# Streaming 40 columns instead of 128 in a recurrence's bf16 rounds, and 104 instead of 128 in its state update

## What was changed

The bf16 operands `x_b` and `z_b` lose their padding: they hold 2 heads x 40 columns for each pair, in place of 4 slots x 64. A bf16 round still has 8 matmuls with 128 x 128 weights, but each streams only its own head's 40 columns and writes those 40 columns of the bank; before, each streamed 128 columns, of which the other head's slot was zeros. The fp32 round keeps its form. The state's update takes the first 104 columns of both operands of a pair in place of 128. The padding of `x_b` and `z_b` is no longer zeroed at the start.

```diff
-        x_b = chunk_sb("x_b", [P, PAIRS, 4, HP], BF16)
-        z_b = chunk_sb("z_b", [P, PAIRS, 4, HP], BF16)
+        x_b = chunk_sb("x_b", [P, PAIRS, 2, D], BF16)
+        z_b = chunk_sb("z_b", [P, PAIRS, 2, D], BF16)
...
-                nc.scalar.activation(filled(x_b), pz.rearrange("p (i q d) -> p i q d", i=PAIRS, q=2)[:, :, :, 0:D],
+                nc.scalar.activation(x_b[:], pz.rearrange("p (i q d) -> p i q d", i=PAIRS, q=2)[:, :, :, 0:D],
...
-            for tile in (x_b, z_b, zz, zf):
+            for tile in (zz, zf):
...
+            def heads_of(tile, p):
+
+                return slots(tile, p)[:, 0:PR]
...
+            def rough_by_head(bank, weights, vectors):
+
+                for p in range(PAIRS):
+                    for q in range(2):
+                        at = p * P + q * HP
+                        ins = nc.tensor.matmul(bank[:, at:at + D], weights[:, p, q, :], vectors[:, p, q, :],
+                                               start=(p == 0 and q == 0), stop=(p == PAIRS - 1 and q == 1),
+                                               skip_group_check=True)
+                return ins
...
-                by_head(pu, n_b, x_b, first=True, last=True).then_inc(c_zj, 1)
+                rough_by_head(pu, n_b, x_b).then_inc(c_zj, 1)
...
-                round_of(n_b, z_b)
+                rough_by_head(pz, n_b, z_b).then_inc(c_zj, 1)
...
-                round_of(n_t, zz)
+                by_head(pz, n_t, zz, first=True, last=True).then_inc(c_zj, 1)
                 if not last:
                     for p in range(PAIRS):
-                        nc.tensor.matmul(of_pair(pu, p), slots(kt[:, buf], p), slots(vp[:, buf], p),
+                        nc.tensor.matmul(of_pair(pu, p)[0:PR, 0:PR], heads_of(kt[:, buf], p), heads_of(vp[:, buf], p),
                                          start=(p == 0), stop=False, skip_group_check=True)
...
-                round_of(n_b, z_b)
+                rough_by_head(pz, n_b, z_b).then_inc(c_zj, 1)
...
-                        ins = nc.tensor.matmul(of_pair(pu, p), slots(bt[:, buf], p), slots(zf, p),
+                        ins = nc.tensor.matmul(of_pair(pu, p)[0:PR, 0:PR], heads_of(bt[:, buf], p), heads_of(zf, p),
                                                start=False, stop=(p == PAIRS - 1), skip_group_check=True)
...
-            pe.wait_ge(c_zero, 8)
+            pe.wait_ge(c_zero, 4)
...
-                nc.vector.tensor_tensor(filled(z_b), x_pairs, zps_first, ALU.subtract).then_inc(c_za, 1)
+                nc.vector.tensor_tensor(z_b[:], x_pairs, zps_first, ALU.subtract).then_inc(c_za, 1)
...
-                nc.vector.tensor_tensor(filled(z_b), z_new, filled(zz), ALU.subtract).then_inc(c_za, 1)
+                nc.vector.tensor_tensor(z_b[:], z_new, filled(zz), ALU.subtract).then_inc(c_za, 1)
```

More of the change, by code:

```diff
@@ L1178, in state_by_rows @@
                 ins.then_inc(c_tj, 1)
-            def round_of(n, z):
-                by_head(pz, n, z, first=True, last=True).then_inc(c_zj, 1)
             def octet(tj, g, bb, following, last):
```

## What the kernel has to compute

```python
for t in range(S):                                   # S = 768, D = 40
    y[:, :, t] = einsum('bhd,bhde->bhe', rt, state)
    Sa = einsum('bhde,bhe->bhd', state, at)
    state_decay = state * wt[:, :, None, :] - einsum('bhd,bhe->bhde', Sa, bt)
    state = state_decay + einsum('bhd,bhe->bhde', vt, kt)
x = _moe_ref(x=y as (3072, 320), ...)                # 8 experts, d_ff 1024
return _moe2_ref(x=x, ...)                           # d_ff 2048
```

## Where the time went without the edit

| what | value |
|---|---|
| time, median of 3 runs | 2183.41 us (2181.37 to 2184.15) |
| time of the profiled execution | 2183.02 us |
| its span | 2181.1 us |
| PE busy | 2153.5 us (99%) |
| PE weight load busy | 1949.5 us (89%) |
| VectorE busy | 1351.0 us (62%) |
| ScalarE busy | 805.5 us (37%) |
| GpSimd busy | 408.8 us (19%) |
| 100 to 400 us, mean granted clock of TensorE | 1.00 of full speed |
| share of PE in the chain that ended last | 97% |

### One profiled run, no edit

How to read it: one execution, slowest core, us unless ns; L and a number is a source line. 1 busy time by engine, 2 the same in 40 slices (tenths; PEclk the granted TensorE clock), 3 DMA queues, 4 the chain that set the end, 5 groups by cost and what they waited for, 6 DMA issues and landing times.

```text
span 2181.1 us, 35774 instructions
## 1 busy us (share of the span) xinstructions
PE 2153.5 (99%) x14644; PEld 1949.5 (89%) x14644; DVE 1351.0 (62%) x2429; ACT 805.5 (37%) x1423; POOL 408.8 (19%) x376
## 2 busy tenths in 40 slices
PE   8999999989999999999999999999999999999999
PEld 7999999878898899999999999998999998999898
DVE  6777777754357655555555555555555566666665
ACT  3433333333223343343343343343333333433333
POOL 4433333311143111111111121121121110110100
PEclk9999999999999999999999999999999999999999
DMA  6333333330101000000000000000000001000001
GB/s 103 65 59 65 64 58 59 63 95 30 47 20 47 27 1 27 27 1 27 27 1 27 27 1 27 25 3 27 17 12 27 6 21 28 1 28 27 1 18 55
DMA packets 193780, 70.49 MB, mean 32 GB/s; under 512 B 153424, under 2 KB 189776, under 8 KB 193616
## 3 DMA queue, kind: packets, MB, share of 16 engines
q1 hardware_dynamic: 193616, 68.19, 14.0%
HBM read 60.31 MB, written 7.86 MB: 31 GB/s over the span
## 4 chain that ended last, share of the span: by engine, by line
PE 97%; DVE 1%; ACT 0%; POOL 0%; issue 0%; DMA 0%; SPq 0%; DVEq 0%; ACTq 0%; POOLq 0%
PE up L1391 19%; PE up L1350 12%; PE yps L1448 9%; PE yps L1449 9%; PE yps L1450 9%; PE up L1398 7%; PE misc L1166 5%; PE yps L1367 4%; PE yps L1365 4%; PE yps L1366 4%; PE yps L1125 3%; PE up L1140 2%; PE up L1098 2%; PE up L1125 1%; PE up L1148 1%; PE misc L1159 1%
## 5 line engine op out<-in xcount | busy, mean ns | idle before, releaser
L1905 DVE SCALAR_TENSOR_TENSOR tok<-yps,prob,tok 128x320 f32<-128x320 f32 x672 | 343.2, 547 | 134.8 <-PE yps L1450 134.6
L1448 PE MATMUL yps<-w2h,hh 128*128 128x320 f32 x1344 | 415.0, 309 | 0.6 <-DVE hl L1888 0.4
L1450 PE MATMUL yps<-w2h,hl 128*128 128x320 f32 x1344 | 415.2, 309 | 0.0
L1449 PE MATMUL yps<-w2l,hh 128*128 128x320 f32 x1344 | 415.1, 309 | 0.0
L892 ACT ACTIVATE up<-up 128x512 f32<-128x512 f32 x252 | 146.7, 582 | 397.0 <-PE up L1391 395.4
L1448 PEld LDWEIGHTS yps<-w2h,hh 128*128 128x128 f32 x1344 | 252.6, 188 | 22.3 <-DVE hl L1888 1.5
L1449 PEld LDWEIGHTS yps<-w2l,hh 128*128 128x128 f32 x1344 | 252.3, 188 | 10.5
L1450 PEld LDWEIGHTS yps<-w2h,hl 128*128 128x128 f32 x1344 | 252.4, 188 | 0.0
L696 POOL TENSOR_TENSOR w1l<-w1l_raw,w1h 128x768 fp32r<-128x768 f32 x68 | 103.0, 1515 | 613.0 <-ACT w1h L801 613.0
L1888 DVE SCALAR_TENSOR_TENSOR hl<-up,hh 128x512 fp32r<-128x512 f32 x168 | 115.5, 688 | 161.3 <-ACT hh L904 161.3
L1888 DVE SCALAR_TENSOR_TENSOR hl<-hl_raw,hh 128x512 fp32r<-128x512 f32 x168 | 117.3, 698 | 147.2 <-ACT hh L904 147.2
(11 more groups left out here) (233 smaller groups left out, 4216.5 us busy)
## 6 DMA issues: line engine op xcount, KB each, us to landing
w2l_raw<-in_moe_w SPq DMA_DIRECT2D x16, 640.0 KB, 5.6
w1l_raw<-in_moe_w SPq DMA_DIRECT2D x32, 256.0 KB, 3.0
xr_raw<-x_dram SPq DMA_DIRECT2D x12, 512.0 KB, 4.0
w1l_raw<-in_moe_w SPq DMA_DIRECT2D x32, 128.0 KB, 3.5
wp<-in_w SPq DMA_DIRECT2D x24, 160.0 KB, 3.1
rp<-in_r SPq DMA_DIRECT2D x24, 160.0 KB, 3.1
vp<-in_v SPq DMA_DIRECT2D x48, 80.0 KB, 3.1
raw<-in_a SPq DMA_DIRECT2D x24, 160.0 KB, 3.6
```

Of the source, the lines that this page charges most:

```text
L1448: nc.tensor.matmul(o, hh[:, tile, c], wh, start=first, stop=False)
L1449: nc.tensor.matmul(o, hh[:, tile, c], wl, start=False, stop=False)
L1450: ins = nc.tensor.matmul(o, hl[:, tile, c], wh, start=False, stop=last)
L1905: nc.vector.scalar_tensor_tensor(out=acc, in0=yps[:, s, 0:DM], scalar=prob_of(blk * NSUB + s, e), in1=acc, op0=ALU.mult, op1=ALU.add).then ...
```

## Measured

Run time went down by 0.76%.

The changed kernel takes 2165.93 us (median of 6 runs, 2165.25 to 2167.54) against 2182.90 us before (6 runs): ratio 0.9924, 95% interval 0.9914 to 0.9935, 17.0 us less.

What follows compares the result with a forecast made beforehand. TensorE was taken to set the pace in the recurrence, with two data-gated places per octet. Rounds 16.7 us plus updates 1 us gave 17.7 us off 2183.4, so 2165.7 us, range 2160 to 2175.

Steps and rivals of the forecast that it cites:

- The sum: Whole kernel: 16.7 us from the rounds plus 1 us from the updates, 17.7 us off 2183.4.
- The rounds' term: Three bf16 rounds per octet, 128 to 40 streamed columns: 0.23 us a round, 0.70 an octet, 16.7 us in 24.
- reason for the price: bf16 rounds: weight load sets what is left; bf16 load 38 ns shorter than fp32's, so 25 to 35 ns a matmul.
- The rival: Loading 128 weight columns holds rounds at 59 ns; only updates' 1 us left, about 2184 us; within 0.2% 0.06, slower 0.01.
- the prediction's subtraction of 38 ns: bf16 rounds: 61 ns per fp32-load matmul, bf16 load 38 ns shorter, so 25 to 35 ns estimated, say 30.
- only 1 us of it as gain: State's two updates: 6.7 us less work in 20 octets, mostly turned into waiting; 0.05 us an octet counted, 1 us.

## Looking back

### Why the prediction was right

**The sum held: 17.7 us off was forecast, 17.0 us came.** The main cause is that three bf16 rounds per octet stream 40 columns in place of 128, which takes one of their matmuls from 56 to 25 ns. With the rounds changed alone the kernel took 16.8 us less (2166.38 against 2183.22 us); with the state's update changed alone 0.9 us less, whose interval holds zero.

**The rounds' term was right, in part by luck.** The prediction took a matmul from 59 to 30 ns, so 0.23 us a round and 0.70 us an octet, 16.7 us in 24. From the start of one matmul to the next it was 56 ns before and 25 ns after: both prices were too high, their difference nearly right, and 8 x (56 - 25) = 0.25 us a round would be 0.74 us an octet. But with the rounds changed alone an octet took 18.12 to 18.13 us in place of 18.83 to 18.84, 0.71 us less. Most of what is missing lies in the transposes behind two of the rounds, of which the prediction said nothing: their second matmul starts 0.124 us behind the first in place of 0.095, and 0.133 us in place of 0.109 (medians of the octets from 100 to 400 us), 0.05 us an octet in all. That the small errors cancel is luck. In either kernel this second matmul starts 0.15 to 0.16 us behind the start of the group's first weight load, so a shorter bf16 matmul ahead of it seems to hide less of that load; no run tried it.

**Its reason for the price was half shown.** It said that after the cut the weight load sets what is left, and took the load's speed from the records: 98 ns for 128 bf16 columns against 136 ns for 128 fp32 columns. That such a load is quick was right and carried the sum: in extra blocks of matmuls, a full bf16 load with 40 streamed columns cost 25 ns, a load of only 96 columns 45 ns. The rival, by which the load of 128 columns holds the rounds at 59 ns, was right to be taken seriously, since 96 weight columns show that a slower load sets a higher price, though 45 ns and not 59. But that at 128 weight columns the load and not something else makes the 25 ns is not shown. If a shorter load record gave as much shorter a spacing, as the prediction's subtraction of 38 ns assumes, 29 ns would have taken the spacing from 45 down to 16 ns, and it stopped at 25. A fixed least distance between matmuls would fit that. But the two need not go one for one: the fp32 transposes with a record of 136 ns and 8 columns went at 62 ns, 11 ns of record and 17 ns of spacing above the 96 bf16 columns. So it stays open.

The Trainium skill, TensorE: Matmul & The Clock Gate, section "Weight-path perf modes — Fast Weight Load (FWL) and DoubleRow", has the quick load for non-fp32 weights of exactly 128 columns; the 45 ns at 96 columns against 25 at 128 agree. The same page, section "Wait — 56ns, not 53.3ns?", states that start to start never drops below about 25 ns; the 25 ns at both 16 and 40 streamed columns agree.

**The updates' shorter matmuls turned into waiting, as forecast.** The work did shrink: each group of four matmuls (eight instructions) fell from 0.89 to 0.73 us, 2 x 0.16 x 20 octets = 6.4 us of matmul time. The prediction counted only 1 us of it as gain, since the work behind either group was started by data and not by TensorE: the last round by `z_b`, which VectorE writes in the second of two operations of 0.49 us, and the dots (the dot products on `sa_t`) by `sa_t`, which ScalarE writes as the last of three copies. Stretches of one octet, from the chain of waits, show where each half went:

| stretch of one octet, us | before | updates alone | rounds alone | both |
|---|---|---|---|---|
| end of the fp32 round to end of the last bf16 round | 1.73 | 1.72 | 1.48 | 1.48 |
| from there to the end of the dots on `sa_t` | 3.30 | 3.27 | 3.33 | 3.29 |
| whole octet | 18.84 | 18.79 | 18.13 | 18.10 |

In the first row only the rounds count, although the update's 0.16 us lies in that stretch too; in the second nothing counts but 0.03 to 0.04 us. The lost time stands in the trace as two waits of the weight load. Ahead of the last round the load stood still for 0.06 us before and for 0.22 to 0.23 us with the shorter updates, with or without the rounds' change: the whole 0.16 us. Ahead of the dots it was 0.12 and 0.23 us, and the 0.04 us that an octet did gain is the room that was left there: the load of the dots started 0.09 us behind the last write of `sa_t` before, and 0.05 us behind it after. 0.04 us in 20 octets is 0.8 us, and the updates alone measured 0.9.

**The rounds kept their gain for the same reason.** The data-gated work is measured from a round's end, so a shorter round moves VectorE's subtraction, ScalarE's copies and their waits along with it. What lies between a round and the data-gated work is free to shrink only down to the length of the other engine's chain.

### What to carry to other kernels

Before counting a shorter matmul as time, look at what starts the next group: if its weight load begins within 0.1 us of another engine's last write, what is cut between the start of that engine's work and the load becomes waiting, while what is cut ahead of the *start* of that engine's work is gained. Padding columns in small bf16 matmuls cost 0.41 ns each, down to about 55 columns, where the 25 ns that a matmul takes at least are reached (an estimate, worked out from 35.5 ns, the mean at 80 columns, and 0.41 ns a column; nothing between 40 and 80 was run); below that nothing is won by narrower operands. Do not trim bf16 weights from 128 to 96 columns to save time: it cost 20 ns a matmul here.

### What the runs showed of the hardware

- 16 and 40 streamed columns cost the same, 25 ns from start to start, with 128 bf16 weight columns at a granted clock of 0.997.
- Fewer weight columns can be dearer: 96 in place of 128, with the same 40 streamed columns, took 45 ns in place of 25, with a load record of 125 in place of 96 ns.
- With fp32 operands both sizes went down together, 128 x 128 to 104 x 104, and a group of four matmuls fell from 0.89 to 0.73 us, 18% for 19% fewer columns.
- A weight load that waits for another engine's result started 0.05 to 0.06 us behind the end of that engine's instruction (`z_b` from VectorE, `sa_t` from ScalarE).
